# Another order for the first rounds, the routing and the third weight load in a fused attention and mixture-of-experts kernel

## The edit

Six groups of instructions are placed elsewhere.

- Loads at the start: the bonus `u` and the second tile's rows come sooner, the small weights later. The halves of the first experts' weights are issued in rounds 4, 6, 8 and 10 instead of 2, 4, 8 and 10.
- First rounds: the routing's constants move from round 2 to between `times_k(0)` and `times_k(1)`; `bonus(1)` goes between the two masks of round 0, and `bonus(2)` behind the masks of round 1.
- The copy x(10) stands behind the last masks instead of behind the gate; the gate takes its one-hot matrix from the one made before.
- The picks stand ahead of the second phase's codes, and the gathers on TensorE are dealt out anew.
- Expert 0's second half tile: its high and low parts come ahead of some splits, its transposes after 5/8 instead of 3/4 of the second products, and some counts move behind the first tile's low part.
- The third weight load (expert 2) waits until the third tile's rows are in and expert 0's half tile has its ReLUs; the splits of expert 2's first four pieces all follow expert 1's ReLUs instead of standing between them.

```diff
--- before.py
+++ after.py
@@ -317,7 +317,7 @@
 
         ROUTED = PHASES[0][1] + 1
         assert ROUTED + 3 == NT
-        HALF_WEIGHTS = (2, 4, 8, 10)
+        HALF_WEIGHTS = (4, 6, 8, 10)
         SCB = ((2, 3), (1, 7))
         CH1_LO, CH1_EARLY = (2, 4, 3, 5), 2
         assert CK == 2 * KD and len(CH1_LO) == CK - POOL_CK
@@ -431,13 +431,13 @@
             for hh in range(2):
                 sp.dma_start(wcol[hh * HALF:hh * HALF + Dh, :], w[hh]).then_inc(s_w_in, 16)
             load_t(0)
+            sp.dma_start(ub[:], u.broadcast_to([P, D])).then_inc(s_u_in, 16)
             load_kr(0)
-            sp.dma_start(ub[:], u.broadcast_to([P, D])).then_inc(s_u_in, 16)
+            load_kr(1)
             load_v(0)
-            load_kr(1)
+            load_t(1)
             sp.dma_start(wg[:], w_small).then_inc(s_small, 16)
             sp.dma_start(gcol[:], gain_in).then_inc(s_small, 16)
-            load_t(1)
             for i in range(1, NT):
                 if i + 1 < NT:
                     load_kr(i + 1)
@@ -571,8 +571,10 @@
             pool.wait_ge(s_wp, 1)
             scale_r(0)
             times_k(0)
+            late_constants()
+            times_k(1)
             for i in range(NT):
-                if i + 1 < NT:
+                if 2 <= i < NT - 1:
                     times_k(i + 1)
                 j = i - 2
                 if 0 <= j < NT - B:
@@ -583,6 +585,8 @@
                     pool.tensor_tensor(state[b][:], stsum[b][:], wst[:], ALU.mult).then_inc(s_st, 1)
                 if i + 1 < NT:
                     scale_r(i + 1)
+                if i == 0:
+                    times_k(2)
                 if i < NT - B:
                     b = i % B
 
@@ -591,8 +595,6 @@
                     need(pool, s_u, i - B + 1)
                     pool.tensor_tensor(ks[b][:].rearrange("p n (a d) -> p (n a) d", a=2)[:, :, 0:Dh], kr[i % KRING][:, 0],
                                        wnT.rearrange("p (h d) -> p h d", h=H)[:, :, 0:Dh], ALU.mult).then_inc(s_ks, 1)
-                if i == 2:
-                    late_constants()
                 if i >= NT - POOL_CK:
                     split_lo(pool, 0, i - NT + POOL_CK)
             for ph in range(NPH):
@@ -666,8 +668,6 @@
                 act.copy(turner[:, :, h * Dh:(h + 1) * Dh],
                          ident[:, h * HALF:h * HALF + Dh].unsqueeze(1).broadcast_to([P, NP, Dh]))
             diagonal(0)
-            act.wait_ge(s_small, 16 * 2)
-            act.copy(turner[:, :, TURN:TB], wg[:]).then_inc(s_turn, 1)
             for i in range(NT + 1):
                 if i in HALF_WEIGHTS:
 
@@ -687,10 +687,11 @@
                     act.wait_ge(s_row, 1)
                     n = PHASES[0][1] // B * P
                     act.activation(keep[:, 0:n], bank[6][0:B, 0:n], ACT.Relu, bias=goes_on[0][0:B, 0, 1:2], scale=-1.0).then_inc(s_keep, 1)
-                if i == 1:
-                    diagonal(1)
-                if 1 <= i < NT - 1:
+                if i + 1 < NT:
                     diagonal(i + 1)
+                if i == 0:
+                    act.wait_ge(s_small, 16 * 2)
+                    act.copy(turner[:, :, TURN:TB], wg[:]).then_inc(s_turn, 1)
                 if i == ROUTED + 1:
                     exps(0)
                 if i > NT - CK:
@@ -745,14 +746,12 @@
             half_relu(0, 1)
             half_hi(0, 1)
             split_hi(act, 1, 2)
+            tiles, before, _, behind, more = expert_regs(act)
+            act.wait_ge(m_t, 3)
+            first_half_hi()
             split_hi(act, 1, 3)
             split_hi(act, 1, 4)
             split_hi(act, 1, 5)
-            tiles, before, _, behind, more = expert_regs(act)
-            act.wait_ge(m_t, 3)
-            first_half_hi()
-            split_done(act, 0)
-            load_weights(act, 2)
             for e in range(E):
                 def tile(i, starts, ends=False):
                     n = before[e] + i
@@ -761,6 +760,12 @@
                         half_hi(n, 0)
                         half_relu(n, 1)
                         half_hi(n, 1)
+                        if starts:
+
+                            split_done(act, e)
+                            act.wait_ge(m_in, 4 * 16)
+                            load_weights(act, e + 2)
+
                         act.wait_ge(m_t, n + 3)
                         xT_hi()
                         return
@@ -777,12 +782,12 @@
                             act.wait_ge(m_g, n * NU + (x + 1))
                             act.activation(hT[:, 0, x * FU:(x + 1) * FU, :], bank[HB[x]][:].rearrange("p (f t) -> p f t", f=FU),
                                            ACT.Relu).then_inc(m_h, 1)
-                            if starts:
+                            if starts and e > 1:
                                 split_hi(act, e + 1, x)
 
                     def rest():
                         if starts:
-                            for c in range(NU, CK):
+                            for c in range(NU if e > 1 else 0, CK):
                                 split_hi(act, e + 1, c)
 
                     if not ends:
@@ -913,10 +918,8 @@
             def gate(ph):
 
                 q = slice(*PHASES[ph])
-                n = q.stop - q.start
-                link(dve.tensor_tensor(sel[:, q], ec[:, q].unsqueeze(2).broadcast_to([P, n, E]),
-                                       code[:].unsqueeze(1).broadcast_to([P, n, E]), ALU.is_equal))
-                link(dve.tensor_tensor(sel[:, q], sel[:, q], pe_[:, q], ALU.mult))
+                dve.wait_ge(s_oh, ph + 1)
+                link(dve.tensor_tensor(sel[:, q], oh[ph][:].rearrange("p e t -> p t e"), pe_[:, q], ALU.mult))
                 link(dve.tensor_reduce(psel[:, q], sel[:, q], AX_X, ALU.add))
                 dve.wait_ge(s_inv, ph + 1)
                 dve.tensor_tensor(X[:, q, D], psel[:, q], psum_[:, q], ALU.mult)
@@ -960,6 +963,18 @@
                 dve.wait_ge(s_rku, i + 1)
                 dve.tensor_reduce(dg[i % B][:], rku[:].rearrange("p (h d) -> p h d", h=H), AX_X, ALU.add).then_inc(s_dg, 1)
 
+            def take_x(j):
+
+                dve.wait_ge(s_bk, j + 1)
+                dve.tensor_copy(X[:, j, 0:D].rearrange("p (n c) -> p n c", n=NP),
+                                bank[4][:, 0:NP * TB].rearrange("p (n c) -> p n c", n=NP)[:, :, 0:TURN]).then_inc(s_x, 1)
+
+            def masked(i, h):
+
+                dve.wait_ge(s_dm, 2 * i + h + 1)
+                dve.copy_predicated(sc[i % B][:, h], causal[:].bitcast(I32).unsqueeze(1).broadcast_to([P, NP, P]),
+                                    bank[SCB[i % B][h]][:].rearrange("p (n t) -> p n t", n=NP)).then_inc(s_sc, 1)
+
             scale_k(0)
             link(dve.tensor_tensor(wsq[:, 0, :], wp[:, :, P - 1], wcol[:], ALU.mult))
             link(dve.tensor_tensor(wsq[:, 1, :], wsq[:, 0, :], wsq[:, 0, :], ALU.mult))
@@ -970,33 +985,34 @@
             dve.wait_ge(s_const, 1)
             for i in range(NT + 1):
                 j = i - 2
-                if j >= 0:
-                    dve.wait_ge(s_bk, j + 1)
-                    dve.tensor_copy(X[:, j, 0:D].rearrange("p (n c) -> p n c", n=NP),
-                                    bank[4][:, 0:NP * TB].rearrange("p (n c) -> p n c", n=NP)[:, :, 0:TURN]).then_inc(s_x, 1)
+                if 0 <= j < NT - B:
+                    take_x(j)
                 if 0 <= j < NT - B:
                     dve.wait_ge(s_u, j + 1)
                     need(dve, s_st, j - B + 1)
                     dve.tensor_tensor(stsum[j % B][:], state[j % B][:], bank[5][:, 0:Dh * NP].rearrange("p (n d) -> p n d", n=NP),
                                       ALU.add).then_inc(s_ss, 1)
-                if 0 < i < NT - 1:
+                if 2 <= i < NT - 1:
                     scale_k(i + 1)
                     bonus(i + 1)
                 if i < NT:
                     dve.wait_ge(s_scp, i + 1)
-                    for h in range(2):
-                        dve.wait_ge(s_dm, 2 * i + h + 1)
-                        dve.copy_predicated(sc[i % B][:, h], causal[:].bitcast(I32).unsqueeze(1).broadcast_to([P, NP, P]),
-                                            bank[SCB[i % B][h]][:].rearrange("p (n t) -> p n t", n=NP)).then_inc(s_sc, 1)
+                    masked(i, 0)
+                    if i == 0:
+                        bonus(1)
+                    masked(i, 1)
                 if i == 0:
                     scale_k(1)
-                    bonus(1)
+                if i == 1:
+                    bonus(2)
+                    scale_k(2)
                 if i == ROUTED:
                     dve.wait_ge(s_late, 1)
                     choose(0)
                 if i == ROUTED + 1:
                     carry_on(0)
                 if i == ROUTED + 2:
+                    take_x(NT - B)
                     chosen(0)
                     exp_sums(0)
                     gate(0)
@@ -1012,12 +1028,12 @@
```

(19 more changed lines are left out.)

## The program it belongs to

```python
def _attn_ref(r, k, v, w, u):
    for t in range(S):                                   # state: [B, H, D, D]
        kt, vt, rt = (k[:, :, t], v[:, :, t], r[:, :, t])
        cur = np.einsum('bhd,bhe->bhde', u[None] * kt, vt)
        y[:, :, t] = np.einsum('bhd,bhde->bhe', rt, state + cur)
        state = w[None, :, :, None] * state + np.einsum('bhd,bhe->bhde', kt, vt)

def _moe_ref(x, w_gate, w_local, w1, w2):
    logits = np.einsum('bsd,de->bse', x, w_gate)
    local_gate = 1.0 / (1.0 + np.exp(-np.einsum('bsd,de->bse', x, w_local).squeeze(-1)))
    for b in range(B):
        prev_e = -1
        for s in range(S):
            fresh_e = int(np.argmax(logits[b, s]))
            if s == 0 or local_gate[b, s] < 0.5:
                e = fresh_e
            else:
                e = prev_e if prev_e >= 0 else fresh_e
            prev_e = e
            p = softmax(logits[b, s])                    # exp of logits less their maximum, over the sum + 1e-9
            out[b, s] = p[e] * (np.maximum(x[b, s] @ w1[e], 0.0) @ w2[e])

def _moe2_ref(x, g_ln, w_ch1, w_ch2):
    xn = (x - mean(x)) / np.sqrt(var(x) + 1e-06) * g_ln
    return x + np.maximum(xn @ w_ch1, 0.0) @ w_ch2
```

## The kernel as it stood

| What | us |
|---|---|
| time, median of 3 (lowest to highest) | 406.94 (406.17 to 407.41) |
| the profiled execution | 405.07 |
| its span | 403.4 |
| TensorE busy in the span (granted clock 0.98 on the mean) | 374.4 |
| VectorE, ACT, GpSimd busy | 220.4, 151.8, 139.2 |
| one steady round of the attention (starts of the state's products, 36.62 to 41.40, on the chain) | 4.78 to 4.79 |
| the constants of the routing on GpSimd (line 522 to 547) | 24.97 to 28.57 |
| the chain's twelve scatters on GpSimd (line 555) | 75.24 to 90.39 and the last one's DMA |
| issue of the third weight load on ACT's queue (lines 370 and 372) | 99.11 and 99.50 |
| row load ahead of the one in rows 2, from issue to landing on the chain | 97.67, 3.14 |
| TensorE busy and granted clock, 20 to 40 us | 18.39, 0.91 |
| 110 to 120 us | 6.00, 0.83 |
| 160 to 300 us | 138.38, 1.00 |

### Its profile

One profiled execution on the slowest core, in us unless ns is written; L12 is line 12 of the kernel. 1 busy time (PEld: TensorE's weight loads), 2 busy tenths in 40 slices (PEclk: granted clock), 3 DMA queues, 4 the chain that ended last, 5 costly groups with the idle time before them and its releaser, 6 DMA issues.

```text
span 403.4 us, 7294 instructions
## 1 busy us (share of the span) xinstructions
PE 374.4 (93%) x2728; PEld 342.6 (85%) x2728; DVE 220.4 (55%) x409; ACT 151.8 (38%) x292; POOL 139.2 (35%) x144
## 2 busy tenths in 40 slices
PE   8599999688769999999999899999999999999993
PEld 7487888347669999999999898889988899888993
DVE  6869989867416482746648596973224632133010
ACT  1656787226208263453826354521012310122000
POOL 5889997570065234160523210501100001000010
PEclk9989999889989999999999999999999999999998
DMA  6998884154979758395560702400000000100000
GB/s 195 357 368 312 285 313 155 47 214 138 371 240 377 263 182 330 106 394 181 208 240 36 277 2 47 152 0 21 29 31 2 0 21 20 41 1 0 21 36 22
DMA packets 16904, 60.85 MB, mean 151 GB/s; under 512 B 2144, under 2 KB 9680, under 8 KB 14560
## 3 DMA queue, kind: packets, MB, share of 16 engines
q10 hardware_dynamic: 2592, 29.89, 20.1%
q1 hardware_dynamic: 11824, 22.53, 16.1%
q0 software_dynamic: 2448, 7.92, 5.1%
HBM read 49.23 MB, written 11.10 MB: 150 GB/s over the span
## 4 chain that ended last, share of the span: by engine, by line
PE 77%; POOL 7%; DMA 6%; issue 3%; DVE 2%; SPq 2%; POOLq 0%; ACT 0%; DVEq 0%
PE bank L1377 22%; PE bank L1379 22%; PE bank L1378 22%; DMA X<-xsort 4%; POOL xsort L555 3%; PE bank L1323 2%; PE bank L1304 2%; DMA tin<-in_rkT 2%; PE bank L1347 2%; PE bank L1298 2%; POOL split L392 1%; PE bank L1389 1%; PE bank L1337 1%; DMA xsort<-X,cpos 1%; PE bank L1372 1%
## 5 line engine op out<-in xcount | busy, mean ns | idle before, releaser
L387 ACT CAST split<-raw 128x1024 fp32r<-128x1024 f32 (+1 forms) x60 | 58.9, 1004 | 0.0
L643 POOL DMA_INDIRECT out<-orow,cpos x12 | 11.7, 971 | 127.1 <-DVE orow L1202 127.1
L392 DVE TENSOR_TENSOR split<-raw,split 128x1024 fp32r<-128x1024 f32 (+1 forms) x40 | 50.1, 1270 | 2.5 <-ACT split L387 2.3
L392 POOL TENSOR_TENSOR split<-raw,split 128x1024 fp32r<-128x1024 f32 (+1 forms) x20 | 46.8, 2359 | 10.1 <-ACT split L387 9.9
L1377 PE MATMUL bank<-xT,split 128*128 128x256 f32 x168 | 47.8, 285 | 1.7 <-issue 1.3
L822 ACT ACTIVATE h2T<-bank 128x512 fp32r<-128x512 f32 x36 | 21.5, 598 | 72.8 <-PE bank L1379 70.6
L1377 PE MATMUL bank<-split,h2T 128*128 128x384 f32 x144 | 48.7, 338 | 0.0
L1379 PE MATMUL bank<-split,h2T 128*128 128x384 f32 x144 | 48.3, 335 | 0.0
L1378 PE MATMUL bank<-split,h2T 128*128 128x384 f32 x144 | 48.2, 335 | 0.0
L1379 PE MATMUL bank<-xT,split 128*128 128x256 f32 x168 | 47.6, 283 | 0.0
L1378 PE MATMUL bank<-xT,split 128*128 128x256 f32 x168 | 47.6, 283 | 0.0
(11 more groups left out here) (197 smaller groups left out, 751.5 us busy)
## 6 DMA issues: line engine op xcount, KB each, us to landing
raw<-in_wexp ACTq DMA_DIRECT2D x16, 1536.0 KB, 8.1
tin<-in_rkT SPq DMA_DIRECT2D x12, 512.0 KB, 7.0
kr<-in_rows_kr SPq DMA_DIRECT2D x12, 384.0 KB, 6.2
raw<-in_wch ACTq DMA_DIRECT2D x2, 2304.0 KB, 9.8
xsort<-zeros SPq DMA_DIRECT2D x8, 388.0 KB, 8.9
X<-xsort SPq DMA_DIRECT2D x8, 388.0 KB, 9.1
ysort<-yrow POOLq DMA_DIRECT2D x7, 388.0 KB, 8.1
X<-ysort SPq DMA_DIRECT2D x3, 776.0 KB, 6.1
```

The costliest lines, as they stand in the source:

```text
L387: act.copy(hi, src).then_inc(s_hi, 1)
L392: eng.tensor_tensor(lo, src, hi.bitcast(F32), ALU.subtract).then_inc(s_lop if c < POOL_CK else s_lod, 1)
L643: pool.indirect_dma_start(out=out, out_offset=bass.IndirectOffsetOnAxis(ap=cpos[:, j:j + 1], axis=0), in_=orow[j % 2][:, :], in_offset=Non ...
```

## Timing with the edit

The edit saved 0.78% of the run time.

The changed kernel took 403.09 us as the median of 8 executions, beside 405.86 us for the kernel before in as many: a ratio of 0.9922, with a 95% interval of 0.9895 to 0.9950. (One execution of the changed kernel, of 1275.2 us, was disturbed: the median of 403.09 us counts it, the ratio does not, and without it the median is 402.71 us.) The other executions lie between 401.27 and 404.21 us. The changed kernel is faster by 0.8%, not by the 1.9% of the forecast, and the time lies above the forecast's range. The profiled execution took 403.64 us, at a mean granted clock of 0.970 where most of the others had 0.977 to 0.979, and the one of the kernel before 405.07 us; so the two traces lie 1.4 us apart, less than the times do.

A forecast was written before the change was run, and what follows sets the result against it. The prediction took TensorE to run back to back after the slow first rounds and to be full from expert 2 on. It summed 2.7 + 0.3 + 5.67 - 0.9 = 7.8 us off 406.94, so 399.2 us, range 396 to 402.6.

The forecast's parts named there:

- 2.7 from the first rounds: First rounds of the attention: 2.7 of the 4.67 us lost there against steady rounds were expected back.
- 0.3 from picks and gathers that stand sooner: Routing: picks ahead of the codes start the first rows' tile about 1 us sooner; 0.3 us counted, GpSimd's scatters limiting.
- 5.67 from the third weight load behind the rows: Expert 0 to expert 1: three TensorE waits of 3.82, 0.39 and 1.46 us were to go away, together 5.67 us.
- 0.9 given back at the start of expert 2: Start of expert 2: later load and splits behind expert 1's ReLUs were to cost 0.9 us of the gain.
- nothing won in the first rounds and half given back later: Upper end of the forecast's range, over the first rounds and the later stages: 402.6 us.
- Three waits: TensorE's waits for the third tile's rows (3.82 us), the split behind them (0.39) and before the second half tile (1.46).
- would just fit: Expert 1: all six pieces of expert 2 split behind its ReLUs just fit, with 0.9 us given back.
- some 7 us: Third weight load, for expert 2: it was expected to end some 7 us later than before.
- the bonus between the two masks: First rounds: round 1's bonus between the masks was to delay the first product with masked scores by about 1 us.
- thought to fill a wait: First rounds, GpSimd: 3.6 us of constants ahead of the fourth r times k were to move into an earlier wait.

## Review

### Why the prediction was wrong

The forecast was 7.8 us less, 399.2 us: 2.7 from the first rounds, 0.3 from picks and gathers that stand sooner, 5.67 from the third weight load behind the rows, less 0.9 given back at the start of expert 2. Measured were 2.8 us between the medians (405.86 and 403.09 us), 0.8% by the ratio (0.9922, 0.9895 to 0.9950), and 1.4 us between the two traced spans (403.4 and 402.0). The forecast started from 406.94 us, the median of three executions, where the kernel before took 405.86 us over eight, so the time came out 3.9 us above the forecast and the gain 5.0 us below it. The range ended at 402.6 us, named as nothing won in the first rounds and half given back later; no sum of the forecast's terms gives that number, and if half of the 5.67 us is meant, 406.94 less 0.3 and 2.84 is 403.8 us. Two steps failed: what is given back behind the moved load, 0.9 us forecast and 4.8 measured, and the first rounds, 2.7 us to be won and 1.7 lost.

**The main cause of what was measured** is the third weight load, placed behind the third tile's rows. The stretch from expert 0's second half tile to expert 1 fell from 17.0 to 10.9 us, and expert 1 itself grew from 17.7 to 22.5 us. With that load and its splits put back and all else kept, the kernel took 406.45 us beside 407.52 us, a ratio of 0.9978 whose interval (0.9947 to 1.0009) reaches 1, and TensorE waited 6.27 us for the rows again.

**The gain of the load was foreseen, its size in part by luck.** Three waits, 3.82 + 0.39 + 1.46 = 5.67 us, were to go away. The first two, 4.2 us, did. The third, ahead of the second half tile, did not (TensorE was idle 1.64 us there). In its place came something that the forecast had not counted: behind the wait of 3.82 us the products of the kernel before ran slower, at a mean granted clock of 0.83 from 110 to 120 us, and with no long idle stretch it stayed at 1.00. That is worth some 1.7 us, and the stage came out 6.0 us shorter. The 0.3 us for the picks met 0.4 by luck too: the first half tile's products stand 2.0 us nearer to the end of the attention, and 1.6 us of that went to a lower clock in them.

**The give-back was mis-sized: 0.9 us forecast, 4.8 measured.** The forecast said that the six pieces of expert 2, split behind expert 1's ReLUs, would just fit. They could not:

- The weights land late. The load moved 9 us back in its issue, from 99.1 to 108.0 us, and in its landing, from 111.4 to 120.6 us (the forecast had some 7 us), while expert 1 starts 5.8 us sooner. With ACT's splits between the ReLUs again, ACT itself waited 5.83 us for the load, until 121.3 us.
- From the landing on, the splits need more time than TensorE has work. ACT's six took 5.8 us and VectorE's four 7.3 us, beside GpSimd's two; with all of them behind the ReLUs they ran from 122.5 to 132.8 us, and the products of expert 1 ended at 130.0.
- VectorE's queue added to it. Its low part of the third piece stood between ReLU parts 3 and 4, waited for ACT, and held TensorE for 3.0 us, with the clock at 0.58 from 130 to 133 us. With VectorE's splits taken behind its ReLU parts expert 1 took 21.1 us instead of 22.5: 1.4 us of the 4.8, in one trace of each. The wait of 3.0 us became one of 3.2 us at the start of expert 2.

Three places of the splits gave 22.5, 21.1 and 23.4 us for expert 1, and none gave back the 17.7. Rows and weights share one set of DMA engines, which moved 412 and 418 GB/s from 112 to 118 and from 118 to 124 us in the changed kernel, at a busy share of 1.01. The wait for bytes was moved from the rows to the weights, and only what had been slack was won: expert 2's last piece was done at 133.4 us in the kernel before, 2.8 us ahead of its start at 136.2, and the best of the three places starts it at 133.2. The Trainium skill, page "DMA: Bandwidth & Descriptors", section "Issuing engines are not separate DMA queues", says that loads issued by different engines end on the same 16 DMA engines and interleave. The traces agree: a row load issued by SyncE took 3.14 us by itself and 11.16 us beside ACT's weights.

**The first rounds had the wrong sign: 2.7 us to be won, 1.7 lost.** The forecast priced the bonus between the two masks at 1 us of delay for the first product, and it was 3.84 us (17.56 instead of 13.72 us). Two terms were missing. The loads at the start stand in another order, and the rows of tile 0 landed at 9.03 us, so the first r times k started at 9.09 instead of 6.80 us; with the load order of before alone it started at 6.69 us, and the fourth product at 31.60 instead of 34.48 us. (The new order puts the bonus's load ahead of these rows and the second tile's rows right behind them; no run tells the two apart.) And the constants, 3.3 us, were thought to fill a wait. They stood ahead of the second r times k, for which the bonus between the masks had to wait. Behind the wait of 6.55 us TensorE ran at half clock, 0.50 from 15 to 20 us. The rest of the step held: from the second product on the rounds are 4.78 us apart, where before they were 6.31 and 5.54. Of this loss 1.05 us came back by the end of the attention, in the stage that holds the copy x(10); no run took that part alone.

**How much of the total the first rounds cost stays open.** With only the loads put back the ratio was 0.9879 (0.9843 to 0.9914), with the whole of the first rounds put back 0.9886 (0.9829 to 0.9942), and both intervals overlap that of the changed kernel. With only the constants put back it was 0.9922, in a kernel whose trace lost 3.4 us to a late load elsewhere. The clock's falls differ from trace to trace: expert 0's first products took 3.9 us in three traces, at a granted clock of 1.00, and 5.5 us in five, at 0.69, and those 1.6 us are as large as what is asked.

### What to carry to other kernels

When a transfer is moved behind another on engines that are full, list the deadline of both: add landing, splits and the contention of the engines that split, and compare that with the work left on the busiest engine. Only the slack of the transfer that moves can be won. An instruction placed into a gap of an in-order queue is free only if what follows it there is not waited for. And when one consumer is moved (here ACT's splits), look in every other engine's queue for the partner that waits for it.

### What the runs showed of the hardware that was not expected

Half clock follows waits as short as 2.53 us: behind one of that length the first product with masked scores took 1.95 us in one kernel, while in the kernel before it took 1.08 us behind 2.56 us. TensorE's two levels came at different points in kernels that had the same instructions there: expert 0's first products took 5.5 us in the changed kernel and 3.9 us in the one with only the third load put back, though the two differ only behind that place. That makes steps of 1.6 us that no change in the order explains.

Beside other transfers a load took far longer than its kind does on the median. The second half of the third weight load, 1536 KB, took 11.9 to 13.1 us in four of these kernels, at issues from 99.5 to 108.4 us, where the median of such halves is 8.4 us in the changed kernel; and one load of r and k took 12.40 us, where the median is 7.0.
